# Attention, mixture of experts and FFN in one program: other banks, another order of splits and another form of counting where the stages meet

## The edit

- The last head gets a bank of its own (`psM`) and its own `oT`; TensorE goes into its weighted sum without the scaling of the head before, and the router does not wait for `w_parts` before its transposes. The router's transposes take three banks in turn.
- The last four chunks of expert 0 are loaded and split during the last pair of heads, where before they were split during the router. For this the attention operands of slots 2 and 3 lie elsewhere in `W`.
- Counts per expert and tile go through one product with ones and a running sum on VectorE (`tensor_tensor_scan` with `going`, which is 0 at each expert's first tile), and `tri` holds -1 in place of 1 elsewhere, so that the 11 accumulating products go away. Two pairs of small VectorE operations are merged.
- The list is made in two parts: the 32 columns that 8 tiles need (`SURE`), then 28 more (`MAYBE`) with products of their own. TensorE waits for both parts before it transposes tile 0.
- Tile 0's x is transposed into four banks, gather by gather, and `hidden_up(0, 0)` waits chunk by chunk. In later tiles the transposes stand behind slices 2 to 5. The last tile's output goes back through four banks.
- ScalarE loads the table of Sigmoid after the router's last Exp; the register `used` is loaded before the expert tiles.

```diff
+            pool.wait_ge(s_S, PS * (PAIRS - 1))
+            for c in range(4, 8):
+                split_chunk(0, c)
             attention_over(pool)
...
-                    at_least(pe, s_norm, hd)
+                    if hd < HEADS - 1:
+                        at_least(pe, s_norm, hd)
+                    else:
+                        pe.wait_ge(s_ud, UNITS * PAIRS)
...
-            back(HEADS - 2)
             for part in range(CHUNKS):
                 weighted(HEADS - 1, part)
+            back(HEADS - 2)
             back(HEADS - 1)
...
-            nc.tensor.matmul(ranks, tri[:], either[:], start=True, stop=False)
-            for T in range(TT - 1):
-                n = TT - 1 - T
-                last = nc.tensor.matmul(ranks[:, T + 1:TT], one[:], either[:, T:T + 1, :].to_broadcast([P, n, E]),
-                                        start=False, stop=T == TT - 2)
-            last.then_inc(s_rank, 1)
+            nc.tensor.matmul(psM[:, 0:TT * E], tri[:], flat, start=True, stop=True).then_inc(s_rank, 1)
...
-                last = nc.tensor.matmul(psM[0:PB, 256:256 + COLS], row_hot[:, j], tile_hot[:, j], start=j == 0, stop=j == 2 * TT - 1)
+                last = nc.tensor.matmul(psM[0:PB, 256:256 + SURE.stop], row_hot[:, j], tile_hot[:, j, SURE], start=j == 0, stop=j == 2 * TT - 1)
             last.then_inc(s_index, 1)
+            pe.wait_ge(s_hot, 6)
+            for j in range(2 * TT):
+                last = nc.tensor.matmul(psM[0:PB, 256 + MAYBE.start:256 + COLS], row_hot[:, j], tile_hot[:, j, MAYBE], start=j == 0, stop=j == 2 * TT - 1)
+            last.then_inc(s_index, 1)
...
-                    if joined and 3 <= f < 3 + DC:
-                        transpose_x(t + 1, f - 3)
+                    if joined and 2 <= f < 2 + DC:
+                        transpose_x(t + 1, f - 2)
...
-            pe.wait_ge(s_table, 1)
-            for c in range(DC):
-                transpose_x(0, c)
+            pe.wait_ge(s_table, 2)
+            used = pe.value_load(table[0:1, E - 1:E], min_val=E, max_val=TILES)
+            for j in range(JB):
+                pe.wait_ge(s_x0[j], 16)
+                for c in range(DC):
+                    mm = nc.tensor.transpose(y_bank[c][:, j * PB:(j + 1) * PB], xg[:, 0, j, c * P:(c + 1) * P], ident[0:PB, 0:PB])
+                    if j == JB - 1:
+                        mm.then_inc(s_xT, 1)
...
+        def rows_bank(t, j):
+            return psT[:, 1] if t < E - 1 else (psT[:, 1], psT[:, 0], *h_bank)[j]
...
+            nc.scalar.preload_act_table(ACT.Sigmoid)
```

More of the change, by code:

```diff
@@ L108, in attention_moe_ffn @@
             prob = tmp(c, "prob", [P, 2, S])
-            oT = tmp(c, "oT", [P, HALF])
+            oT_head = tmp(c, "oT", [P, 2, HALF])
             q_hi = tmp(c, "q_hi", [P, S], F32R)
@@ L146, in attention_moe_ffn @@
             chosen = tmp(c, "chosen", [P, 2, TT, E])
[L147 to L152, removed]
+            either = tmp(c, "either", [P, E, TT], F32R)
+            going = tmp(c, "going", [P, E, TT])
+            upto = tmp(c, "upto", [P, E, TT])
+            rank = tmp(c, "rank", [P, E, TT])
+            tiles_f = tmp(c, "tiles_f", [P, E + 1])
+            end_f = tmp(c, "end_f", [P, E + 1])
+            base_f = tmp(c, "base_f", [P, E])
+            place = tmp(c, "place", [P, E, TT])
             placed = tmp(c, "placed", [P, 2, TT, E])
@@ L158, in attention_moe_ffn @@
             tile_is, tile_hot = low_space[:, 0], low_space[:, 1]
+            SURE, MAYBE = slice(0, E * JB), slice(E * JB, COLS)
             later = tmp(c, "later", [P, E - 1, E - 1])
@@ L164, in attention_moe_ffn @@
             expert_f = tmp(c, "expert_f", [P, E])
-            spilled = tmp(c, "spilled", [P, TT, E])
+            spilled = tmp(c, "spilled", [P, E, TT])
             slot_c = tmp(c, "slot_c", [P, 3, 2 * TT])
@@ L197, in stack, with oT, av_bank @@
         def stack(slot, which):
[L198 to L201, removed]
+            if slot < 2:
+                at = BLOCK // 2 + slot * BLOCK + which * S
+            else:
+                n = (slot - 2) * 4 + which
+                at = 2 * BLOCK + n * S if n < 6 else 2 * BLOCK + (n + 2 * NT) * S
             return W[:, at:at + S]
         QA, QB, KA, KB = range(4)
+        def oT(hd):
+            return oT_head[:, hd // (HEADS - 1)]
+        def av_bank(hd):
+            return psM if hd == HEADS - 1 else psV
         def unit_bank(u, first):
@@ L219, in logit_ps, with router_bank @@
             return psS[0:4 * E, g // 2, g % 2, 0:GN]
+        def router_bank(T):
+            return (psT[:, 0], psT[:, 1], psM[:])[T % 3]
         def transposed(j):
@@ L272, in attention_moe_ffn @@
         s_xg = [sem("s_xg0"), sem("s_xg1")]
+        s_x0 = [sem(f"s_x0{j}") for j in range(JB)]
         s_xT = sem("s_xT")
@@ L301, in attention_moe_ffn, with x_bank @@
         y_bank = [psS[:, 1, 0], psS[:, 1, 1], psV, psM]
+        h_bank = [psS[:, 0, 0], psS[:, 0, 1]]
+        def x_bank(t, c):
+            return y_bank[c] if t == 0 else psT[:, 0]
+        def rows_bank(t, j):
+            return psT[:, 1] if t < E - 1 else (psT[:, 1], psT[:, 0], *h_bank)[j]
         LATER = (4, 5, 6, 7, 0, 1, 2, 3)
@@ L340, in attention_over @@
             eng.wait_ge(s_stk, 96 * PAIRS)
+            eng.wait_ge(s_norm, HEADS)
         @block.sync
@@ L405, in _ @@
                     stage_chunk(0, pr)
+            for c in range(6, 8):
+                stage_chunk(0, c)
             for b in range(B):
@@ L408, in _ @@
                 sp.dma_start(x_rows[b], x_sb[:, :, b * DM:(b + 1) * DM]).then_inc(s_x, 16)
-            for block, c in order[6:8 * E]:
+            for block, c in order[8:8 * E]:
                 stage_chunk(block, c)
@@ L477, in _ @@
             nc.gpsimd.tensor_scalar(iota_round[:], iota[:, 0:COLS], ROUND, None, ALU.add).then_inc(s_const2, 1)
-            nc.gpsimd.affine_select(out=tri_f[:], in_=one_f[:], compare_op=ALU.is_gt, fill=0.0, base=0,
+            nc.gpsimd.memset(tri_f[:], 0.0).then_inc(s_const2, 1)
+            nc.gpsimd.memset(going[:], 1.0).then_inc(s_const2, 1)
+            nc.gpsimd.memset(tiles_f[:, 0:1], 0.0).then_inc(s_const2, 1)
+            pool.wait_ge(s_const2, 8)
+            nc.gpsimd.memset(going[:, :, 0:1], 0.0).then_inc(s_const2, 1)
+            nc.gpsimd.affine_select(out=tri_f[:], in_=tri_f[:], compare_op=ALU.is_gt, fill=-1.0, base=0,
                                     pattern=[[1, P]], channel_multiplier=-1).then_inc(s_const2, 1)
-            for c in range(4, 8):
-                split_chunk(0, c)
             pool.wait_ge(s_table, 1)
@@ L502, in _ @@
             gather_x(0)
+            used = pool.value_load(table[0:1, E - 1:E], min_val=E, max_val=TILES)
             for c in range(8):
@@ L511, in _ @@
                     split_chunk(t, c)
-            used = pool.value_load(table[0:1, E - 1:E], min_val=E, max_val=TILES)
             def over(t):
@@ L530, in over @@
                     pool.wait_ge(s_dn, FC * (t + 1))
+            pool.wait_ge(s_table, 2)
             over(E)
@@ L618, in weighted @@
                     pe.wait_ge(s_v[hd // 2 % 2], 16 * (hd // 4 + 1))
-                    at_least(pe, s_norm, hd)
+                    if hd < HEADS - 1:
+                        at_least(pe, s_norm, hd)
+                    else:
+                        pe.wait_ge(s_ud, UNITS * PAIRS)
                 for c in (2 * part, 2 * part + 1):
                     for half in range(2):
-                        last = nc.tensor.matmul(psV[half * D:(half + 1) * D, 0:HALF],
+                        last = nc.tensor.matmul(av_bank(hd)[half * D:(half + 1) * D, 0:HALF],
                                                 v_raw[:, hd // 2 % 2, hd % 2, c * D:(c + 1) * D],
@@ L630, in back @@
                 for j in range(NT // 2):
-                    last = nc.tensor.transpose(psV[:, j * P:(j + 1) * P], oT[:, j * P:(j + 1) * P], ident[:])
+                    last = nc.tensor.transpose(av_bank(hd)[:, j * P:(j + 1) * P], oT(hd)[:, j * P:(j + 1) * P], ident[:])
                 last.then_inc(s_back, 1)
@@ L670, in _ @@
                 b, t = divmod(T, NT)
-                if T >= 2:
-                    pe.wait_ge(s_rod, T - 1)
+                if T >= 3:
+                    pe.wait_ge(s_rod, T - 2)
                 for c in range(DC):
-                    last = nc.tensor.transpose(psT[:, T % 2, c * P:(c + 1) * P],
+                    last = nc.tensor.transpose(router_bank(T)[:, c * P:(c + 1) * P],
                                                x_sb[:, t, b * DM + c * P:b * DM + (c + 1) * P], ident[:])
@@ L686, in _ @@
             pe.wait_ge(s_either, 1)
-            nc.tensor.matmul(psS[:, 1, 1, 0:TT * E], one[:], either[:].rearrange("p t e -> p (t e)"),
-                             start=True, stop=True).then_inc(s_count, 1)
-            ranks = psM[:, 0:TT * E].rearrange("p (t e) -> p t e", e=E)
-            nc.tensor.matmul(ranks, tri[:], either[:], start=True, stop=False)
-            for T in range(TT - 1):
```

(99 more changed lines are left out.)

20 lines of the change are left out of this document (10 added, 10 removed).

## The program it belongs to

```python
scores = np.where(q_bucket[:, :, :, None] == k_bucket[:, :, None, :], scale * q @ k.T, -1e9)
x = softmax(scores) @ v                        # (1536, 512) after the heads are joined
noisy_logits = x @ w_gate + np.log1p(np.exp(x @ w_noise)) * noise
top2 = np.argpartition(-noisy_logits, 2, axis=1)[:, :2]   # and top2_w, their softmax
for e in range(8):
    for k in range(2):
        mask = top2[:, k] == e
        out[mask] += top2_w[mask, k, None] * (np.maximum(x[mask] @ w1[e], 0.0) @ w2[e])   # 512 -> 1024 -> 512
h = out @ w_in                                 # 512 -> 2048
return (h * (1.0 / (1.0 + np.exp(-1.702 * h)))) @ w_out
```

## The kernel as it stood

| what | us |
|---|---|
| median of 3 runs (1000.44 to 1003.67) | 1000.86 |
| the profiled execution, its own time | 1001.94 |
| its span | 1000.1 |
| TensorE busy in the span | 888.9 (89%) |
| last pair's steps end, last head's output scaled, router's first transpose | 296.3, 304.07, 305.22 |
| router's logits transposed for the top-2 choice | 326.1 |
| granted TensorE clock, 340 to 362 us, as a share of full speed | 0.50 |
| last expert tile ends, FFN's first product begins | 690.29, 716.96 |
| ScalarE's table load before Ln (chain of waits, at 327.01) | 1.28 |
| chain without an entry before the FFN's first `down` (at 724.13) | 1.53 |

### Profiler output for the unedited kernel

How to read it: one execution, slowest core, us unless ns; L and a number is a source line. 1 busy time by engine, 2 the same in 40 slices (tenths; PEclk the granted TensorE clock), 3 DMA queues, 4 the chain that set the end, 5 groups by cost and what they waited for, 6 DMA issues and landing times.

```text
span 1000.1 us, 13285 instructions
## 1 busy us (share of the span) xinstructions
PE 888.9 (89%) x4897; PEld 772.2 (77%) x4897; DVE 395.5 (40%) x745; ACT 351.3 (35%) x631; POOL 418.7 (42%) x251
## 2 busy tenths in 40 slices
PE   3799999999987359999999999997499999999997
PEld 3566666666654359999999999996389999999996
DVE  4577767776643611222222222221343333333222
ACT  1576676667663111121212211211222232333222
POOL 1222010000007099999999999982891010000000
PEclk8799999999998669999999999999599999999999
DMA  7445643553204044455455564443431101000000
GB/s 160 114 112 139 164 95 84 149 143 84 91 1 132 20 128 140 144 170 175 154 173 167 153 207 134 159 155 96 127 106 55 41 22 41 31 0 0 32 1 32
DMA packets 66777, 103.34 MB, mean 103 GB/s; under 512 B 31676, under 2 KB 33724, under 8 KB 66716
## 3 DMA queue, kind: packets, MB, share of 16 engines
q1 hardware_dynamic: 55216, 76.65, 26.9%
q0 software_dynamic: 4480, 13.11, 4.4%
q10 hardware_dynamic: 7020, 12.78, 3.9%
HBM read 64.57 MB, written 19.07 MB: 84 GB/s over the span
## 4 chain that ended last, share of the span: by engine, by line
PE 82%; DVE 7%; issue 3%; ACT 3%; DMA 2%; SPq 2%; POOL 1%; ACTq 0%; DVEq 0%; POOLq 0%
PE psS L726 15%; PE psS L816 14%; PE psS L831 9%; PE psS L743 7%; PE psV L622 7%; PE psT L611 5%; PE psS L600 5%; PE psV L831 5%; PE psV L743 4%; PE psM L743 4%; DVE W L885 2%; PE psM L587 2%; PE psT L755 2%; PE psT L709 1%; ACT probT L1173 1%
## 5 line engine op out<-in xcount | busy, mean ns | idle before, releaser
L455 POOL TENSOR_TENSOR W<-staged,ones_col 128x1024 fp32r<-128x1024 f32 x80 | 152.0, 1900 | 116.8 <-DMA staged<-in_moe_w 99.7
L457 POOL TENSOR_TENSOR W<-staged,W 128x1024 fp32r<-128x1024 f32 x80 | 191.9, 2398 | 6.3
L726 PE MATMUL psS<-xT_hi,W 128*128 128x416 f32 x512 | 143.7, 362 | 10.2 <-ACT xT_hi L1219 10.2
L816 PE MATMUL psS<-x2T_hi,W 128*128 (+1 forms) x512 | 134.5, 344 | 1.6 <-DVE x2T_lo L1113 1.6
L891 DVE TENSOR_REDUCE neg_max<-psS 128x1 f32<-128x768 f32 x96 | 91.6, 954 | 49.8 <-PE psS L600 48.9
L1164 ACT ACTIVATE prob<-psS,exp_arg 128x768 f32<-128x768 f32 x96 | 95.7, 996 | 33.8 <-DVE exp_arg L894 33.8
L1053 DVE SCALAR_TENSOR_TENSOR hT_lo<-psS,hT_hi 128x416 fp32r<-128x416 f32 x64 | 37.9, 591 | 167.3 <-ACT hT_hi L1225 167.3
L600 PE MATMUL psS<-W 128*128 128x384 f32 x384 | 94.4, 369 | 10.6 <-DMA W<-k_hi 8.9
L726 PEld LDWEIGHTS psS<-xT_hi,W 128*128 128x128 f32 x512 | 93.2, 190 | 12.7 <-ACT xT_hi L1219 11.7
L816 PEld LDWEIGHTS psS<-x2T_hi,W 128*128 128x128 f32 x512 | 95.0, 192 | 6.8 <-issue 2.0
L1173 ACT ACTIVATE probT<-psT 128x768 f32<-128x768 f32 x96 | 78.1, 814 | 61.5 <-PE psT L611 59.7
(11 more groups left out here) (183 smaller groups left out, 1330.4 us busy)
## 6 DMA issues: line engine op xcount, KB each, us to landing
staged<-in_moe_w SPq DMA_DIRECT2D x64, 512.0 KB
ys_dram<-x_sb ACTq DMA_DIRECT2D x60, 208.0 KB
W<-q_hi SPq DMA_DIRECT2D x32, 192.0 KB, 3.4
W<-k_hi SPq DMA_DIRECT2D x32, 192.0 KB, 3.7
staged<-in_moe_w_in SPq DMA_DIRECT2D x8, 512.0 KB
staged<-in_moe_w_out SPq DMA_DIRECT2D x8, 512.0 KB
q_raw<-in_q SPq DMA_DIRECT2D x16, 192.0 KB, 4.0
k_raw<-in_k SPq DMA_DIRECT2D x16, 192.0 KB, 3.7
```

The source lines that it names most:

```text
L455: nc.gpsimd.tensor_tensor(W[:, at:at + CH], staged[:, n % 2], ones_col[:].to_broadcast([P, CH]), ALU.mult).then_inc(s_whi, 1)
L457: nc.gpsimd.tensor_tensor(W[:, at + BLOCK:at + BLOCK + CH], staged[:, n % 2], W[:, at:at + CH].bitcast(F32), ALU.subtract).then_inc(s_spli ...
L726: mm = nc.tensor.matmul(psS[:, 0, f % 2, 0:TM], W[:, at:at + P], x[:, t % 2, c], start=c == 0 and n == 0, stop=c == DC - 1 and n == 2)
L816: mm = nc.tensor.matmul(psS[:, 0, f % 2, 0:GN], W[:, at:at + P], x[:, bass.ds(buf + c * GN, GN)], start=c == 0 and n == 0, stop=c == DC - ...
```

## A guess before measuring

TensorE was taken to set the end, with no holes inside the expert and FFN stages, so only waits at joints could go. Gains of 27 us, less 2 us for GpSimd, gave 976 us, range 969 to 985.

## On the chip

Change in run time: -2.3%.

| what | before | after |
|---|---|---|
| median, us | 1001.87 (1000.44 to 1003.67, 4 runs) | 978.81 (977.65 to 979.45, 4 runs) |
| ratio to before | | 0.9768, 95% interval 0.9747 to 0.9789 |
| span of the profiled execution | 1000.1 | 977.7 |

The account below looks back on a forecast made before the run.

Parts of the forecast that it names:

- Waits between expert tiles: Where expert tiles meet, products wait 1.3 us for the last transposed chunk; transposes one slice earlier remove 9.0 of 10.2 us.
- Start of tile 0: From list to first expert product, 17.5 us with four serial rounds; four banks make it some 12, gaining 5.5 us.
- Last head and router's entry: Attention to router: the last head's own bank gives 1.9 us, not waiting for the weight parts 1.1 us more.
- a rival with a chance of 0.02: GpSimd's four splits in the last pair hinder VectorE, over 2.5 us in each of 12 steps: 1004 us; slower, chance 0.02.
- Router: In the router's 20.9 us, three banks hide evictions between its transposes: about 3 us, an estimate.
- Counting: The 11 accumulating products, 2.29 us, give way to a scan and an addition on VectorE, leaving 1.1 us gained.
- First 32 columns: Making 32 of 60 list columns first halves two VectorE operations, gaining 1.5 us.
- Last tile's output: The last expert tile's serial output, until 697.8 us, gives 3 us.
- Preloaded table: Loading ScalarE's Sigmoid table ahead of the expert tiles gives 1.3 us.
- GpSimd's pace: Expert stage: GpSimd needs 40.5 us per expert, TensorE 39.8 without its wait; its lead shrinks, 2 us may be given back.

## Afterwards

### Why the prediction was right

The main cause, with some 9 of the 23 us, is the order of work where two expert tiles meet. With the transposes of the next x one slice earlier as the only change, the kernel before went from 1001.27 to 992.86 us; with that alone undone, the changed kernel went from 978.8 to 988.4 us (8.5 us by the ratios). In the profile of before it is the 10.2 us for which `hidden_up` waits for ScalarE's `xT_hi`: seven waits of 1.28 us between tiles, and one at the start. The second cause is the start of expert tile 0. From the list of tokens to the first product it took 17.5 us and takes 11.2. With tile 0's x through one bank again it took 15.3, so the four banks are worth 4.1 us there, and 3.0 at the third `hidden_up`; the total rose by 3.0 us too, though with intervals that overlap. The other 2 us fit transposing the first gathers before the last has landed and starting the product chunk by chunk, which was read from the traces and not tried alone. None of the smaller terms below was tried alone either; they are differences between one trace of each kernel.

Point by point, what was forecast and what came:

- **Waits between expert tiles, forecast 9.0 us: 9.7 in the trace.** The period of a tile fell from 41.05 to 39.67 us, 1.38 a joint where the idle time counted 1.28. The reasoning was right: TensorE alone set the pace, and the wait ended on an operation that could be issued a slice earlier.
- **Start of tile 0, forecast 5.5 us: 6.2, of which 0.9 was given back.** The two kernels' windows show the clock: before, it is 0.50 (1.2 GHz) in 364 to 368 us and 1.00 (2.4 GHz) from 368; after, 0.50 in 353 to 357 and 0.80 on average in 357 to 361. The 24 products of the first `hidden_up` and the second took 7.17 us after and 6.31 before. So the products that start earlier run at 1.2 GHz for longer.
- **Last head and router's entry, forecast 1.9 and 1.1 us: 2.1 and 1.0**, as forecast. But the attention before it ended 1.6 us later, and 0.9 of this comes from the four splits that GpSimd now makes beside the last pair of heads. The forecast had such a cost only as a rival with a chance of 0.02, on the grounds that nothing of it was to be seen in the router. That step failed. In the router VectorE's large operations read PSUM, and ran 0.69 us with or without GpSimd beside them. The operations that are held up here have all their operands in SBUF: `exp_arg` took 1.78 us for 0.16, `row_den` 2.34 for 0.17, each ending with the GpSimd operation beside it, and with the splits 8 columns wide they took 0.16 again. From 257 us, just before the first split, to the copy of the last head but one it takes 40.2 us in the three executions with the wide splits and 39.2 to 39.3 in the four without. The other 0.7 us stood already before the first split. The trace of before had such rows in another place: the first sums of two gathered rows in front of the FFN take 0.75 us alone, and 2.38 and 2.23 us beside GpSimd's splits.
- **Router, forecast 3 us: 1.2 in this execution, 2.0 in two others with the same router.** Three banks do not make the steady state faster; a group of three tiles took 4.0 us before and takes 4.3 after (products at 311.40, 315.71, 320.05). The logits of a group need all three tiles, and each comes through ScalarE (0.46 us, then 0.46 for the logits' copy, 0.49 for the next tile) and VectorE (0.70) behind 0.45 of transposes and 1.53 of products. The gain is at the start: before, the clock stood at 0.50 from 306.6 to 313.4 us, and after it is 1.00 until 321. Then it fell to 0.50 under the last products and transposes. In two other executions with the same code up to there it fell only after them, and the stage took 18.9 us where it took 19.7 here and 20.9 before. So 0.8 of the shortfall is this execution's, and 1.0 is the forecast's: it took evictions for the limit. What the banks alone do was not tried.
- **Counting, forecast 1.1 us: 1.0. First 32 columns, forecast 1.5: 1.4.** Both were worked out from operations in the profile of before; the two operations on the columns went from 1.66 and 1.58 to 0.96 and 0.88 us.
- **Last tile's output, forecast 3 us: 2.15.** The output itself came 2.5 us sooner (7.5 to 5.0 us from the tile's end to the last write), and the write then took 3.08 us for 2.79.
- **Preloaded table, forecast 1.3 us: 0.** That is the length of a table load, and the chain has a gap of 1.53 us before the FFN's first `down`; but the load is not in it. Timeline of the kernel before:

```profile
716.01 1.28 ACT L1297 ACT_TABLE_LOAD   x1
721.18 0.49 ACT L1297 ACTIVATE sig<-psS 128x384 f32<-128x384 f32 x1 [3.89 <-PE psS L816]
722.58 2.38 POOL L457 TENSOR_TENSOR W<-staged,W 128x1024 fp32r<-128x1024 f32 x1
722.85 2.52 DVE L1123 TENSOR_TENSOR g_lo<-g_sb,g_hi 128x384 fp32r<-128x384 f32 x1 [0.59 <-ACT g_hi L1300]
```

  After the load ScalarE waits for TensorE for 3.89 us, so the load cost nothing. The gap, 1.85 us after the change, ends in both kernels behind one VectorE operation from SBUF to SBUF, `g_lo`, of 2.52 us where the next takes 0.56. It too stands beside a split on GpSimd, of 2.4 us.
- **GpSimd's pace, forecast 2 us given back: none to be seen.** The forecast had a lead of 11 us at tile 2 that shrinks by 8 and then by 0.7 a tile. Five tiles on, that makes -0.5 us at tile 7 and not -2. It came to 3.4 us at tile 2, then 0.6 less a tile, and 0.4 at tile 7, so the path was right. It is close: with the splits moved back behind the attention, TensorE did wait for GpSimd at tiles 6 and 7 (0.32 and 0.70 us), in an execution in which GpSimd itself waited 1.1 us longer for loads of weights.

The forecast's gains add up to 27.4 us (it says 27), with 2 off for GpSimd. Too much were 1.8 in the router, 1.3 for the table and 0.85 at the last tile; 1.6 were lost in the attention and 0.9 at tile 0's start. Too little were 0.7 each for the joints and for tile 0. That gives the 22.4 us of the spans. So the two large terms were right by their mechanism. That the total came so close is in part luck, as the misses of the others were partly made up by the 2 us for GpSimd and the larger gains of those two.

### What to carry to other kernels

Where stages are software-pipelined, look for the wait that stands at every joint: a wait of 1.3 us on a producer that could be issued one slice earlier is paid at each of seven joints, and moving it cost nothing here. Before work is moved to an idle GpSimd beside a busy stage, look at that stage's small VectorE operations, those from SBUF to SBUF above all, and not at its PSUM reads. Follow the second-fastest engine's lead through the stage: at tile 7 it went from 14.3 us to 0.4. What shortens the way from the list to the first product, or a tile's period, takes from that lead; what makes the list itself earlier moves both engines. And read a stage's cost from an event just before the change in it: positions from the start of the span differed by up to 1.8 us between executions of the same code.

### What the runs showed of the hardware

Beside GpSimd's splits, VectorE operations with all operands in SBUF were held until the GpSimd operation ended. `exp_arg`, which reads `neg_max` twice and writes 2 columns, took 1.78 us, ending at 267.57 us with the GpSimd operation's 267.55; `row_den`, a scalar added to 6 columns, took 2.34 us, ending at 278.61 with its 278.59. The wait is the rest of the GpSimd operation, whatever the VectorE operation's own size. Reductions from PSUM (0.94 to 0.96 us) and a product of PSUM with an SBUF operand (0.54) ran as ever beside the same operations. Beside a zero fill on GpSimd, which reads nothing, a copy from SBUF to SBUF took 3.10 us for 0.20, and a subtraction of two SBUF inputs 0.22, as ever. The Trainium skill has this in "SBUF — State Buffer", section "SBUF: two separate sides": the pair of ports that the two engines share is "an exclusive lock, not a bandwidth split", and GpSimd contends for it with a VectorE operation that runs in a two-port mode, or that has two SBUF inputs while GpSimd reads SBUF; whichever starts first has it for the whole instruction. The traces agree with the numbers above, for the two inputs of `exp_arg` beside a split (1.78 us) and those of the subtraction beside the fill (0.22). Whether `row_den` and the copy ran in a two-port mode no trace shows.

TensorE's clock was at its full level (1.00, 2.4 GHz) in the router's first 17 us after the change (303.7 to 321.0). There TensorE goes from one head's sum straight into the last one, and then has some 2 us with only six transposes of 0.2 us before the router. In the kernel before it had 1.9 us with three such transposes ahead of the last sum and 2.9 us with three behind it, and the clock was at half (0.50, 1.2 GHz) for some 7 us of the router, from 306.6 us. At expert tile 0 the products ran at half the clock for the first 5.0 to 5.4 us in four executions with four banks (in the changed kernel from 353.3 to 358.3 us), and for some 3 us where one bank and its waits stood ahead of them (355.6 to 358.4, and 364.7 to 367.9 in the kernel before). This is how part of an earlier start is given back.
